# Splitting the angle products around the next chunk's keys and scores, and loading the token weights later

**Trace summary.** The page is one execution under the profiler, slowest core; times in us unless marked ns, Lnnn a source line. Parts: engine busy times, 40 slices in busy tenths (PEclk is TensorE's granted clock), DMA queues, the critical chain, the costliest instruction groups (busy, mean ns, idle before and its releaser), DMA issues.

```text
span 420.5 us, 8642 instructions
## 1 busy us (share of the span) xinstructions
PE 410.0 (98%) x3598; PEld 390.0 (93%) x3598; DVE 292.1 (69%) x422; ACT 179.7 (43%) x273; POOL 141.8 (34%) x128
## 2 busy tenths in 40 slices
PE   8959999999999999999999999999999999999997
PEld 4648888799999999999989999999999999999996
DVE  2656887689989997234433995666446899999941
ACT  1345666644445556212121267134336733355500
POOL 2545795410120003999260018199350100000000
PEclk9998999999999999999999999999999999999999
DMA  8776771775396112001110330001022965520121
GB/s 300 284 268 217 270 299 51 140 141 158 114 188 195 56 51 91 11 0 51 50 51 0 151 150 0 2 0 51 0 76 98 338 167 131 95 75 20 56 84 67
DMA packets 12485, 47.84 MB, mean 114 GB/s; under 512 B 1184, under 2 KB 3360, under 8 KB 10656
## 3 DMA queue, kind: packets, MB, share of 16 engines
q1 hardware_dynamic: 9632, 34.21, 22.1%
q0 software_dynamic: 2672, 12.98, 14.2%
q10 hardware_dynamic: 144, 0.11, 0.1%
HBM read 41.00 MB, written 6.29 MB: 112 GB/s over the span
## 4 chain that ended last, share of the span: by engine, by line
PE 93%; issue 2%; DVE 2%; ACT 1%; DMA 1%; POOL 1%; SPq 0%; ACTq 0%; DVEq 0%; POOLq 0%
PE ps L1281 85%; PE ps L1359 1%; PE ps L1318 1%; DMA qkv_in<-qkv 1%; PE ps L1476 1%; PE ps L1374 1%; PE ps L1336 1%; PE ps L1300 1%; ACT x_hi L696 0%; DVE w_sq L909 0%; DVE turn L962 0%; DVE ps L959 0%; ACT fold L709 0%; POOL x_lo L593 0%; POOL k_dec L579 0%
## 5 line engine op out<-in xcount | busy, mean ns | idle before, releaser
L1281 PE MATMUL ps<-tw,zs 128*128 128x384 f32 x504 | 88.1, 335 | 0.0
L1281 PEld LDWEIGHTS ps<-tw,zs 128*128 128x128 f32 x504 | 87.3, 188 | 0.1
L1281 PE MATMUL ps<-h_ops_c,w_even 128*128 128x384 f32 x288 | 50.6, 334 | 0.0
L1281 PEld LDWEIGHTS ps<-h_ops_c,w_even 128*128 128x128 f32 x288 | 50.0, 188 | 0.0
L1281 PE MATMUL ps<-u_a,w 128*128 128x384 f32 x210 | 39.9, 334 | 0.0
L1281 PE MATMUL ps<-u_b,w 128*128 128x384 f32 x210 | 39.9, 334 | 0.0
L727 ACT ACTIVATE zs<-z 128x768 fp32r<-128x768 f32 x28 | 23.5, 844 | 32.8 <-PE ps L1281 19.8
L1281 PEld LDWEIGHTS ps<-u_a,w 128*128 128x128 f32 x210 | 36.7, 188 | 0.0
L1281 PEld LDWEIGHTS ps<-u_b,w 128*128 128x128 f32 x210 | 36.7, 188 | 0.0
L1281 PE MATMUL ps<-ut,w_sq 128*128 128x384 f32 x192 | 35.5, 338 | 0.0
L1281 PE MATMUL ps<-w_sq,x_hi 128*128 128x512 f32 x96 | 32.3, 419 | 2.8 <-issue 1.8
(11 more groups left out here) (143 smaller groups left out, 778.0 us busy)
## 6 DMA issues: line engine op xcount, KB each, us to landing
qkv_in<-qkv SPq DMA_DIRECT2D x11, 1024.0 KB, 5.9
raw<-tok POOLq DMA_DIRECT2D x6, 1152.0 KB, 9.2
stage<-weights SPq DMA_DIRECT2D x11, 512.0 KB, 3.3
w_raw<-ch POOLq DMA_DIRECT2D x6, 768.0 KB, 7.0
cols_out<-res SPq DMA_DIRECT2D x2, 1536.0 KB, 5.2
total<-cols_out SPq DMA_DIRECT2D x4, 768.0 KB, 11.2
cols_out<-total SPq DMA_DIRECT2D x16, 192.0 KB, 1.8
raw<-tok SPq DMA_DIRECT2D x6, 384.0 KB, 6.6
```

Source lines behind the costliest of these rows:

```text
L1281: mm = pe.matmul(dst, left(l), right(r), start=first and n == 0, stop=last and n == 2, skip_group_check=True)
```

**Old kernel.**

| what | us |
| --- | --- |
| median of 3 runs | 421.55 |
| the profiled execution, its own time | 422.64 |
| its span | 420.5 |
| TensorE busy (share of the span) | 410.0 (98%) |
| VectorE, ScalarE, GpSimd busy | 292.1, 179.7, 141.8 |
| TensorE busy in 20 to 30 us, 30 to 40 us | 6.84, 8.85 |
| the same in 40 to 50, 50 to 60, 60 to 70, 70 to 80 us | 10.00, 10.00, 9.99, 9.16 |
| granted clock, 20 to 30 and 30 to 40 us | 1.00, 0.83 |
| DMA share, 20 to 30 and 30 to 40 us | 0.88, 0.50 |
| one chunk on TensorE in the chain of waits, from 41.81 us: inside and carried 0.62, 0.23, 0.48 (keys and values), 0.47 (scores), 0.23, 0.59 (turn x), 2.76 (angle products, 12 matmuls) | 5.38 |
| start of the last chunk's angle products in the chain of waits | 79.87 |

**Computes.**

```python
for t in range(S):                                   # attention, S = 768, D = 64, 2 x 8 heads
    state = gamma * state + k[t] (outer) v[t]
    y[t] = scale * q[t] @ state
x = y as (2, 768, 512)
theta = x @ w_theta                                  # the angle products
zr, zi = x * cos(theta), x * sin(theta)
u = x + w_tok_r @ zr + w_tok_i @ zi                  # over the tokens
x2 = u + relu(u @ w_ch)
h = relu(x2.T @ w_tok1) @ w_tok2
v = x2 + h.T
out = v + relu(v @ w_ch1) @ w_ch2
```

**Patch.** The angle products of a chunk are cut into blocks 0 and 1, which come before the next chunk's keys and scores, and blocks 2 and 3, which stay at the end. The six thirds of the token weights are loaded three chunks later and split two chunks later, and the load of half 1 (`tok[1]`) follows the last chunk's load. The load of the fifth chunk (g = 4) waits for the state of the third. For the last chunk alone, `finish_x` and `x_high` stand earlier in the lists of VectorE and ScalarE.

```diff
@@ sync @@
                 elif g == 3:
                     sp.wait_ge(theta_lo, 2)
+                elif g == 4:
+                    sp.wait_ge(inner_ready, 3)
                 load_chunk(g)
-                if 3 <= g < 9:
-                    load_third(g - 3)
-                if g == NG - 2:
-                    sp.wait_ge(tok_lo, 3)
-                    sp.dma_start(raw[:, 1, :], tok[1]).then_inc(w12_in1, 16)
+                if g >= 6:
+                    load_third(g - 6)
+            sp.wait_ge(tok_lo, 3)
+            sp.dma_start(raw[:, 1, :], tok[1]).then_inc(w12_in1, 16)
@@ gpsimd @@
             for g in range(NG):
-                if 4 <= g < 10:
-                    token_low(1 - (g - 4) // 3, (g - 4) % 3)
+                if g >= 6:
+                    token_low(1 - (g - 6) // 3, (g - 6) % 3)
@@ scalar @@
             for g in range(NG + 2):
+                if g == NG - 1:
+                    x_high(g)
                 if g >= 2:
                     cosine(g - 2)
-                if g < NG:
+                if g < NG - 1:
                     x_high(g)
...
-                if 3 <= g < 9:
-                    token_high(1 - (g - 3) // 3, (g - 3) % 3)
+                if 5 <= g < 11:
+                    token_high(1 - (g - 5) // 3, (g - 5) % 3)
@@ vector @@
             for g in range(2, NG + 2):
+                if g == NG - 1:
+                    finish_x(g)
                 reduce_angle(g - 2)
                 if g + 1 < NG:
                     weigh(g + 1)
-                if g < NG:
                     finish_x(g)
-                if g + 1 < NG:
                     advance_inner(g + 1)
                     advance_outer(g + 1)
@@ tensor @@
             for g in range(3, NG):
                 inside(g)
                 carried_in(g, False)
+                theta(g - 1, range(0, 2))
                 if g + 1 < NG:
                     keys_values(g + 1)
                     scores(g + 1)
                 carried_in(g, True)
                 turn_x(g - 2)
-                theta(g - 1)
+                theta(g - 1, range(2, NK))
             theta(NG - 1)
```

**Outcome.** New time over old: 1.0146, so slower.

The kernel after takes 428.12 us (median of 4 runs, 427.88 to 429.15), the one before 421.65 us beside it. The ratio is 1.0146, 95% interval 1.0107 to 1.0184. A second comparison of the same two kernels gave 1.0117 (1.0080 to 1.0154). So the change makes the kernel slower by 1.2 to 1.5%, about 5 to 6.5 us, where 420.3 us was forecast.

What follows compares the result with a forecast made beforehand. TensorE was taken to bind from 36 to 76 us, the new loop adding 0.39 us a chunk. 27.5, eight times 5.77, then 4.6 gave 78.2 against 79.87; predicted 420.3 us, 8 in 10 within 417.3 to 423.2.

Steps and rivals of the forecast that it cites:

- the larger cost: New loop from one early half to the next through x_lo: 5.77 us, 0.39 over TensorE's 5.38, 3.1 us over eight chunks.
- The part behind the scores: Loop terms after scores: 0.06 to the mask, 0.60 finish_x, 0.72 x_hi, 0.71 to x_lo, 1.30 and 0.05 for x_lo.
- The part on TensorE: Loop terms on TensorE: 1.38 us for the early half, 0.48 for keys and values, 0.47 for scores.
- The code stops: Two early TensorE stops, 1.78 and 2.49 us, read as code arriving late behind data; both counted in up to 5.8 us recoverable.
- The sum: Early half at 27.5, eight rounds of 5.77, then 4.6: last chunk's angle products at 78.2 us against 79.87.
- the last step: End of the sum: 4.6 us to the last chunk's angle products, after eight rounds of the loop.
- The early half of chunk 2: First early half of angle products, waiting for x_low to about 27.5 us, some 1.7 us after TensorE comes free.
- The clock held: Twelve early angle matmuls took 4.30 us instead of 2.76 at lower clock; 1.6 us less if it holds, otherwise nothing.
- The way to the other side: Stops are not from data in the way and stay in part, loop costs its 3 us in full: 423.5 us.

**Why the prediction was wrong.**

**The main cause.** The early half of the angle products stands ahead of the next chunk's keys and scores. That makes a chunk 6.19 us long instead of 5.38 in steady state. With this cut alone, and the loads as they were, the kernel took 427.62 us (ratio 1.0113, interval 1.0071 to 1.0156), and from `inside` of chunk 4 to the last transposition of x it needed 56.23 us, against 50.00 in the kernel before: 6.23 us more. With the angle products left whole and only the loads and the last x changed, the kernel took 422.34 us (0.9984), at 5.38 us a chunk and 50.10 us for the same stretch.

**What the 0.81 us a chunk is made of.** Two parts. First, a loop of waits: the early half needs x_lo, the low part of x, of its chunk, and x_lo needs the y of that chunk, which comes only after the early half of the chunk before, keys, values, scores and the mask. The round takes 6.18 us in the chain of waits. With the early half moved behind the scores the wait was gone and the chunk took 5.76 us. Second, the cut itself, 0.37 us: without any wait, 1.58 + 1.38 us for two halves instead of 2.75 us in one piece, and 0.39 instead of 0.23 us for the small matmuls behind the early half. With the early half behind the scores, where that cost is left and the loop isn't, the kernel still had a ratio of 1.0051 (1.0009 to 1.0092). The two parts add up to the 0.81, but they aren't independent: the dearer halves lie inside the loop and lengthen it too.

The Trainium skill, in "TensorEngine Tiling (Array Packing)", section "Key Properties", says that "Changing tiling mode (not just tile) drains the TensorE". The trace agrees as far as it goes: the angle matmuls run as 128 by 128 and the groups around them as 64 by 64, and one more pair of such changes in a chunk cost 0.37 us. No run separates the draining from what else a cut may cost.

**The step that failed.** The prediction saw the loop and named it as the larger cost, but gave it 5.77 us, 0.39 over TensorE's 5.38. The part behind the scores was right: it was summed to 3.44 us and is 60.94 - 57.55 = 3.39. The part on TensorE was not: 1.38 + 0.48 + 0.47 = 2.33 us was taken for the early half, keys and values, and scores, and they take 1.66 + 0.62 + 0.51 = 2.79. Of the 0.46 us that were missing, 0.28 are in the early half, 0.14 in keys and values and 0.04 in the scores. The 1.38 was half of an unbroken run of twelve angle matmuls, and the 0.48 that of a small group behind another small one. A half that starts behind small matmuls costs more (1.58 us even without a wait), and so does the first small group behind it (0.62). So the cost of the cut on TensorE was put at nothing. Both could have been read in the trace of the kernel before, where six such matmuls behind a small group take 1.59 us and `inside`, the first small group behind the angle products, takes 0.62. The rest, 0.08 and 0.04 us, appears only in the loop, where the group starts after a wait or the mask waits for its result. Eight rounds at 6.19 instead of 5.77 are 3.4 us.

**The code stops didn't go away.** The prediction took two stops of 1.78 and 2.49 us, in which TensorE waits for nothing that the profile shows, for code that comes late behind data, and counted both as gained. The first was gone in all five traces with the new loads, where three traces with the old ones had 1.78, 2.09 and 2.10 us. So that one goes with the order of the loads. In their place after had stops of 0.68 and 1.30 us among the scores of two later chunks, whose rounds became 7.13 and 7.71 us: 2.5 us in all over the 6.19 of the rest, 2.0 of it the stops themselves. With the last x alone put back, and so with the same loads and the same list for TensorE, the kernel had neither of the two. With the loads changed and the angle products left whole, the second stop was still 0.98 us and a third of 0.61 us stood at 69 us. In repeated executions the stops stood at the same matmuls with other lengths (2.49 us became 0.59; 0.68 and 1.30 became 0.86 and 1.03).

The reading as code late behind data was neither refuted nor shown. In all eight traces each of the 14 stops that no engine explains ends 2.2 to 2.6 us after a packet of the instruction queue has started, and in the 2 us ahead of that packet the DMA share (the mean busy share of the 16 DMA engines) was 0.84 to 1.06. What failed is the step from there to a gain: the loads were moved and not removed. In after, the first two thirds go out at 31.17 and 38.15 us, each right behind a chunk's load, and the packets of its two stops start in the midst of those transfers, at 34.9 and 42.2 us, with a DMA share of 1.02 and 0.98 ahead of them. With the angle products left whole, two chunk loads without a third gave a share of 0.95 ahead of the stop of 0.98 us. But full DMA engines don't always bring a stop: in the kernel before, one such packet at 61.5 us had a share of 1.02 ahead of it and no stop followed. So how long the stops are isn't settled by the order of the loads alone, and a sum that books them as gain is unsafe.

**The sum.** The last chunk's angle products were expected at 78.2 us and started at 84.38, 6.2 us later: 3.4 for the loop's true length, 2.5 for the stops, 0.3 in the last step (4.87 us instead of 4.6). Behind that 0.7 us more were lost up to the last transposition, 0.55 of them a wait for the sine part of the chunk before last. That its angle work was put behind the last x isn't the cause of the loss: with the last x back in its old place, the stretch from the last `inside` to the last transposition was 13.23 us instead of 13.41.

**What was right.** The early half of chunk 2 started at 27.53 us, 27.5 was forecast. It waited 1.69 us for x_lo behind the held back load, 1.7 was forecast. That both came out so closely is partly luck: in a repeated execution of the same kernel the half started at 29.66 us, after a wait of 2.84. The clock held in the first trace of after (1.00 from 30 to 40 us, 0.83 before), and at chunk 4 the kernel was 3.7 us ahead. All of that had been given back by chunk 6. The way to the other side that the prediction named, the stops staying in part and the loop costing its full price, is the one that came true; it was priced at only 423.5 us because the loop was taken too short.

**The new loads by themselves** (with the last x, the angle products left whole) gave nothing that can be measured, although the first stop was gone with them. Keys and values of the fifth chunk then waited 1.92 us for the held back load, and the stop and the low clock behind it stayed (0.98 us; 3.92 us for twelve angle matmuls that take 2.75 at full clock), and the stop at 69 us came on top. Whether the later thirds without the gate would be faster wasn't tried.

**What to carry to other kernels.**

Before a piece of work is moved ahead in an engine's list, walk from its start to the start of the same piece one turn later, through all engines, and compare the sum with the turn of the busiest engine: here 6.18 us against 5.38, so the busiest engine of the kernel became one that waits. Take each term of such a loop from a place where the same group stands behind the same kind of neighbour: half of an unbroken run, and a small group behind another small one, came out 0.46 us too short here. And count how often an engine changes between forms of matmul: one more change to the large form and back cost 0.37 us a chunk even where nothing waited.

**What the runs showed that was not expected.**

- Cutting a run of twelve 128 by 128 matmuls of 512 columns once, with 64 by 64 matmuls between the halves, costs 0.37 us without a wait: 5.75 us a chunk against 5.38.
- Stops of TensorE that no engine explains stand at fixed matmuls of a kernel, and their length changes from execution to execution: 1.78 and 2.49 us, then 2.09 and 0.59 us in the same kernel. One packet of the instruction queue starts 2.2 to 2.6 us before each of the 14 stops in the eight traces ends (at 22.7 for the stop that ends at 25.20, at 42.2 for the one that ends at 44.56, in steps of 0.1 us). In the 2 us ahead of each of these packets the DMA share was 0.84 or more, and no packet up to 78 us that came with less was followed by a stop. Several packets with as much brought none. No run took data away from one of these packets and changed nothing else, so that the data make the packet late is argued and not shown.
- A change in the lists of VectorE and ScalarE that acts only at 80 us went with a trace without the two stops at 37 and 44 us. As the lengths vary between executions anyway, one trace can't tell whether it was the change; the difference of 2.6 us in the span should not be credited to it.
